# Attention and dense layer of a transformer block: own and neighbouring probabilities in one block, first tiles without a neighbour, a split start, and `w_out` scaled by ScalarE

## The chip, the cores and the metric

The kernel runs on one core of one Trainium2 chip. The metric is the device time of a run in microseconds. A profiled execution of the same program gives the trace from which all rows below come; its span is the time from the first to the last instruction on the core.

## What is computed

Three stages follow each other: attention with sinks and a sliding window, a dense layer with a SoLU and a normalisation, and a layer of 8 experts of which each token uses one.

```
B, H, S, D = 4, 8, 768, 64;  n_sink, window = 4, 128
scores = q @ k.T / sqrt(D)
keep   = (pos_k < n_sink) | ((0 <= pos_q - pos_k) & (pos_q - pos_k < window))
a      = softmax(where(keep, scores, -1e9));   x = a @ v            # 3072 tokens x 512
h      = x @ w_in (512 x 1024)
solu   = h * softmax(h)
ln     = (solu - mean) / sqrt(var + 1e-6) * g_ln
x2     = ln @ w_out (1024 x 512)
e      = argmax(x2 @ w_gate)                                         # 8 experts
out    = gate[e] * (relu(x2 @ w1[e]) @ w2[e])
```

## The kernel before

The 3072 tokens are 24 tiles of 128. A batch has NQ = 6 tiles. Since the window is as wide as a tile, tile a needs its own 128 keys, the 128 keys of its neighbour a - 1, and 4 sink keys: WIN = 260 columns of scores a head, in the order neighbour, sinks, own. The first tile of a batch (a = 0, 6, 12, 18) has no neighbour; its neighbour's columns are masked.

Every operand of a product is split into a high part (fp32r) and the rest, so that three products (hh, hl, lh) stand for one: `KH`/`KL` for keys, `WIH`/`WIL` for w_in, `WOH`/`WOL` for w_out, `xTh`/`xTl` for the transposed attention output, `LTh`/`LTl` for the transposed, normalised `ubuf`.

All five engines run a list of instructions in a fixed order, written out by hand in one `iteration(t, ...)` function for each engine; semaphores tie them together. Iteration t works on attention tile a = t + 1, on the first dense product of tile t (m1, 24 products into `HB`) and on the second one of tile t - 1 (m2, 48 products into `XB`). In one iteration:

- TensorE: m1 in three pieces with `qk` (scores of one pair of heads, into `S`) between them, then `flip` (transposes of probabilities into the PSUM bank `PT`) between pieces of m2, then `flip_sinks`, `pv` (products of `pts` with the values `vt`), `flip_solu` 0, `sinks`, `flip_solu` 1 (transposes of `ubuf` into `HB`), and `qk` of the next tile's first pair. m1 of the next tile waits for `LTl`, since it overwrites `HB`.
- VectorE: `mask_scores` (adds the mask, takes the row's extreme into `nmax`), `invert` (reciprocal of the sum of exponentials, `rinv`), `half_max`, `solu`, the statistics of the normalisation, `split_q_low` (low part of the queries `qs`), `lT_lower` (`LTl`), `x_low` (`xTl`). In iteration 0 and 1 also the work on w_out.
- ScalarE: exponentials (`exps`), copies out of PSUM (`move_pt`: `PT` to `pts`), the high parts (`split_k_high`, `split_q_high`, `in_high`, `out_high`), `solu_exp`.
- GpSimd (POOL): `normalise` (multiplies `prob` by `rinv`), `split_low` (`KL`), `copy_sinks`, `norm_solu` (a power, a one-element product, then `ubuf` in two halves), `send_row`.
- SyncE (SP) issues the loads in a fixed order, and waits in it: V1 (`load_v(1, 1)`) waits until the products of tile 0 are done.

w_out is scaled with g_ln ahead of its split, and w_gate is folded through it (`wprime`): its product with w_outT, which is loaded into a spare part of the key tiles (`parked`).

Of the kernel before, what the change touches and what calls it, by code (L numbers as in the profile page):

```python
# [16 lines left out]
P = 128  # L17
# [3 lines left out]
def pipeline_kernel(nc, kT, qT, v, vsink, w_in, w_out, w_outT, g_ln, w_gate, w1, w2, out,  # L21
# [20 lines left out]
    KCOL = P + NQ * STEP  # L42
# [19 lines left out]
    with ctx:  # L62
# [31 lines left out]
        mask = sb(one, "mask", [P, NMASK, WIN], BF16)  # L94
        attn_end = nc.sbuf_base
# [40 lines left out]
        wso.append(nc.alloc_sbuf_tensor_at("wso1", [P, F], F32, offset=raw_row0))  # L136
# [30 lines left out]

        k_in = [sem(f"k_in{i}") for i in range(2)]
# [16 lines left out]
        normed = sem("normed")  # L185
        transposed = sem("transposed")
        pt_out = sem("pt_out")
        weighted = sem("weighted")
# [8 lines left out]
        w_high = sem("w_high")  # L197
        w_low = sem("w_low")
        wo_in = [sem(f"wo_in{i}") for i in range(2)]
# [3 lines left out]
        wp_flip = sem("wp_flip")  # L203
        w_scaled = sem("w_scaled")
# [46 lines left out]
        def masks_made(i):  # L251

            return 4 + 4 * (i + 1) + min(i + 1, 2)
# [12 lines left out]
        def window_of(i):  # L266

            return bass.ds(i * STEP, WIN)
# [3 lines left out]
        def _(sp):  # L272
            def load_k(a, par):

                if a >= 2:
                    sp.wait_ge(k_low, a - 1)
# [29 lines left out]
            load_kq(0, 0)  # L306
            load_v(0, 0)
            for c in range(DC):
                sp.dma_start(wst[c][:, :], w_in[P * c:P * c + P, :]).then_inc(wst_in[c], 16)
            load_vs(0, True)  # L310
            load_kq(1, 1)
# [3 lines left out]
            def load_out(k):  # L315

                if k >= 2:

                    sp.wait_ge(wo_low, k - 1)
                sp.dma_start(wso[k % 2][:, :].rearrange("p (j n) -> p j n", j=2),  # L320
                             w_out[2 * P * k:2 * P * k + 2 * P, :].rearrange("(j p) n -> p j n", p=P)).then_inc(wo_in[k % 2], 16)

            load_out(0)
            load_out(1)
# [59 lines left out]
        def _(pool):  # L384
# [8 lines left out]
            def make_mask(i):  # L393
# [15 lines left out]
                pool.wait_ge(pool_const, n + 3)

                if i == 0:
                    pool.memset(own[:, 0:n_sink] if n_sink else sinks, 0.0 if n_sink else MASKED).then_inc(pool_const, 1)
                elif i == 1:
                    pool.memset(prev[:, 0:n_sink] if n_sink else sinks, 0.0 if n_sink else MASKED).then_inc(pool_const, 1)
                else:
                    pool.memset(sinks, 0.0 if n_sink else MASKED).then_inc(pool_const, 1)
                if i <= 1:
                    pool.wait_ge(pool_const, n + 4)
                    pool.memset(sinks, MASKED).then_inc(pool_const, 1)
# [20 lines left out]
            def split_low(a, par, i):  # L440

                pool.wait_ge(k_high, a + 1)
                cols = bass.ds(P + i * STEP, STEP)
# [45 lines left out]
            def iteration(t, par, i, att, moe, row, ahead=None):  # L489
# [3 lines left out]
                if att:  # L493
# [8 lines left out]
                    if second:  # L502
                        out_low(0)
# [1003 lines left out]
```

## Time and profile before

| | us |
|---|---|
| median of 3 runs | 890.19 (889.38 to 891.42) |
| the profiled execution | 890.03 |
| its span | 888.3 |
| TensorE busy | 833.9 (94%) |
| ScalarE busy | 465.8 (52%) |
| VectorE busy | 458.8 (52%) |
| GpSimd busy | 371.7 (42%) |

A busy time is the sum of an engine's instructions over the whole span; it doesn't tell which engine a stage waits for. Attention and dense layer run from the start to about 500 us, the experts after that; the change touches only the first part.

### The profile page before, as it was taken

The numbers are of one execution on the slowest core, as the hardware profiler recorded it, in microseconds if no ns is written. First come the engines' busy times: TensorE is split into PE (matmuls) and PEld (weight loads), VectorE is DVE, ScalarE is ACT, GpSimd is POOL, SyncE is SP. The second block draws the span as 40 slices with busy tenths as digits, with TensorE's granted clock in tenths as the row PEclk, the third lists the DMA queues.
The fourth block names the chain that finished last, engine by engine and source line by source line (L and its number), as shares of the span: only waits on it lengthen the run. The fifth ranks groups of instructions, "written<-read, shape, count | busy, mean of one in ns | idle before, by whom it ended". The sixth has DMA issues, their size and how long they took to land.

```text
span 888.3 us, 17276 instructions
## 1 busy us (share of the span) xinstructions
PE 833.9 (94%) x5349; PEld 710.8 (80%) x5350; DVE 458.8 (52%) x1553; ACT 465.8 (52%) x1063; POOL 371.7 (42%) x498
## 2 busy tenths in 40 slices
PE   3899999999999999999997479999999999999995
PEld 2679888999888999888996458888888888887884
DVE  4776677776677776776776541232321412345220
ACT  5665666665666665666654243342432633556221
POOL 5875655556655556555543403030040400307100
PEclk9899999999999999999999679999999999999998
DMA  9742343332334223433105294161251711634110
GB/s 277 208 110 62 81 112 94 86 73 73 89 98 113 74 73 73 106 88 82 26 24 202 72 339 169 40 223 47 70 195 36 233 36 42 224 111 139 47 38 21
DMA packets 39022, 95.63 MB, mean 108 GB/s; under 512 B 5677, under 2 KB 7725, under 8 KB 38960
## 3 DMA queue, kind: packets, MB, share of 16 engines
q1 hardware_dynamic: 30624, 74.62, 30.0%
q0 software_dynamic: 4160, 12.61, 3.6%
q10 hardware_dynamic: 4176, 7.63, 3.1%
q8 instruction: 31, 0.51, 0.3%
q14 instruction: 31, 0.25, 0.1%
HBM read 80.14 MB, written 15.76 MB: 108 GB/s over the span
## 4 chain that ended last, share of the span: by engine, by line
PE 80%; DVE 5%; ACT 5%; issue 3%; POOL 2%; DMA 2%; SPq 1%; ACTq 1%; POOLq 0%; DVEq 0%
PE XB L1303 15%; PE HB L1431 14%; PE HB L1277 14%; PE bank L1453 12%; PE bank L1457 6%; PE bank L1241 3%; PE bank L1441 3%; PE bank L1226 2%; PE bank L1243 2%; PE bank L1227 2%; DVE LTl L925 2%; PE HB L1318 2%; PE bank L1216 2%; PE bank L1217 2%; ACT LTh L655 2%
## 5 line engine op out<-in xcount | busy, mean ns | idle before, releaser
L450 POOL TENSOR_SCALAR prob<-prob,rinv 128x260 f32<-128x260 f32 x192 | 91.2, 487 | 173.9 <-DVE rinv L874 173.9
L562 POOL DMA_INDIRECT out<-yr,ids x28 | 28.3, 1011 | 225.6 <-issue 225.3
L605 ACT ACTIVATE prob<-prob,nmax 128x260 f32<-128x260 f32 x192 | 96.8, 507 | 42.8 <-DVE nmax L857 41.0
L1187 DVE TENSOR_TENSOR hTl<-bank,hTh 128x512 fp32r<-128x512 f32 x56 | 38.0, 689 | 152.8 <-ACT hTh L821 149.8
L539 POOL TENSOR_TENSOR WL<-est,WH 128x1024 fp32r<-128x1024 f32 x24 | 58.5, 2465 | 71.1 <-ACT WH L685 71.0
L816 ACT ACTIVATE hbuf<-HB 128x512 f32<-128x512 f32 x56 | 33.4, 596 | 85.1 <-PE HB L1431 85.1
L613 ACT COPY pts<-bank 128x512 f32<-128x512 f32 x96 | 55.9, 582 | 41.7 <-PE bank L1227 41.4
L857 DVE CUSTOM_DVE_ANT_0 prob<-bank,mask 128x260 f32<-128x260 f32 x192 | 74.6, 425 | 4.2 <-PE bank L1217 3.0
L1019 DVE TENSOR_TENSOR WL<-est,WH 128x1024 fp32r<-128x1024 f32 x40 | 50.2, 1287 | 51.4 <-ACT WH L685 51.2
L925 DVE TENSOR_TENSOR LTl<-HB,LTh 128x512 fp32r<-128x512 f32 x48 | 33.1, 689 | 84.3 <-ACT LTh L655 84.3
L685 ACT CAST WH<-est 128x1024 fp32r<-128x1024 f32 x64 | 63.2, 1046 | 21.6 <-issue 12.7
L834 ACT ACTIVATE yr<-bank,gates 128x512 f32 x28 | 19.3, 689 | 103.7 <-PE bank L1457 103.7
L1216 PE MATMUL bank<-KH,qs 128*128 128x260 f32 x192 | 57.9, 322 | 10.7 <-DVE qs L976 10.5
L1453 PE MATMUL bank<-WH,hTh 128*128 128x512 f32 x224 | 64.2, 409 | 0.0
L1431 PE MATMUL HB<-WH,x2h 128*128 128x512 f32 x224 | 62.3, 400 | 1.6 <-DVE x2l L1170 1.6
L1431 PE MATMUL HB<-WL,x2h 128*128 128x512 f32 x224 | 62.2, 400 | 0.0
L1453 PE MATMUL bank<-WL,hTh 128*128 128x512 f32 x224 | 62.0, 399 | 0.0
L1431 PE MATMUL HB<-WH,x2l 128*128 128x512 f32 x224 | 61.7, 397 | 0.0
L444 POOL TENSOR_TENSOR KL<-kraw,KH 128x1056 fp32r<-128x1056 f32 x24 | 59.2, 2466 | 4.7 <-ACT KH L592 4.1
L1303 PE MATMUL XB<-WOL,LTh 128*128 128x260 f32 x384 | 60.2, 291 | 0.0
L1303 PE MATMUL XB<-WOH,LTl 128*128 128x260 f32 x384 | 60.2, 290 | 0.0
L1277 PE MATMUL HB<-WIH,xTh 128*128 128x512 f32 x192 | 54.0, 403 | 4.3 <-DVE LTl L925 4.1
(169 smaller groups left out, 2085.2 us busy)
## 6 DMA issues: line engine op xcount, KB each, us to landing
est<-w SPq DMA_DIRECT2D x64, 512.0 KB, 5.0
kraw<-kT SPq DMA_DIRECT2D x48, 264.0 KB, 4.3
qraw<-qT SPq DMA_DIRECT2D x48, 256.0 KB, 5.0
xs<-routed ACTq DMA_DIRECT2D x29, 257.0 KB, 2.7
vt<-v SPq DMA_DIRECT2D x24, 256.0 KB, 3.1
routed<-padrow SPq DMA_DIRECT2D x8, 257.0 KB, 3.4
wst<-w_in SPq DMA_DIRECT2D x4, 512.0 KB, 6.8
wso<-w_out SPq DMA_DIRECT2D x4, 512.0 KB, 6.7
```

The source lines that it names most:

```text
L444: pool.tensor_tensor(KL[:, :, cols], kraw[par][:, :, :], KH[:, :, cols], ALU.subtract).then_inc(k_low, 1)
L450: pool.tensor_scalar(prob[:, h, :], prob[:, h, :], rinv[:, h:h + 1], 1.0, ALU.mult, ALU.mult).then_inc(normed, 1)
L539: pool.tensor_tensor(WL[par][:, c, :], est[c][:, :], WH[par][:, c, :], ALU.subtract).then_inc(ew_lowp, 1)
L605: act.activation(prob[:, h, :], prob[:, h, :], ACT.Exp, bias=nmax[:, h:h + 1], scale=-1.0, accum_out=esum[:, h, 0:1]).then_inc(exped, 1)
L613: act.copy(pts[:, p, :], PT[:, :]).then_inc(pt_out, 1)
L685: act.copy(WH[par][:, c, :], est[c][:, :]).then_inc(ew_high, 1)
L857: dve.tensor_tensor_reduce(out=prob[:, h, :], in0=S[h % 2][:, 0:WIN], in1=mask[:, min(i, NMASK - 1), :], scale=-SCALE, scalar=3e38, op0=AL ...
L1216: pe.matmul(S[h % 2][:, 0:WIN], qs[par][:, h, :], KH[:, h, window_of(i)], start=True, stop=False)
L1277: op = pe.matmul(HB[:, n * DM:n * DM + DM], x[:, P * c:P * c + P], w[:, c, n * DM:n * DM + DM], start=(k, c) == ("hh", 0), stop=(k, c) == ...
L1303: op = pe.matmul(XB[:, n, 0:XH], x[:, P * c:P * c + P], w[:, c, n * XH:n * XH + XH], start=(k, c) == ("hh", 0), stop=(k, c) == ("lh", FC - 1))
L1431: op = pe.matmul(HB[:, n * DM:n * DM + DM], x[:, P * c:P * c + P], w[par][:, c, n * DM:n * DM + DM], start=(k, c) == ("hh", 0), stop=(k, c ...
L1453: pe.matmul(OT[:, :], hTh[:, P * f:P * f + P], w[:, DC + f // 2, (f % 2) * DM:(f % 2) * DM + DM], start=(j == 0 and k == "hh" and c == 0), ...
```

## The change

- **One block of probabilities.** A query at place i of its tile sees its own tile's keys up to i and its neighbour's keys above i. The two halves never fill the same column, so GpSimd adds the neighbour's probabilities to the own ones (`merged`), and TensorE transposes the sum once: two `flip` of 4 heads each, and not four of 2 heads with 2 blocks. There are still two products a head, of the merged block and of the neighbour's part. `keep_prev` (VectorE) makes the neighbour's part out of `PT` with a triangle `below`; `v_differ` (GpSimd) puts V(a-1) - V(a) in the place of V(a-1). Merged x V(a) + neighbour's part x (V(a-1) - V(a)) is the same sum as before.
- **First tiles without a neighbour** (`lone`): scores of 132 columns, no merge, no `keep_prev`, one product a head.
- **Tile 0 pair by pair**: its keys and queries are loaded, split and used for two heads at a time (`load_first`, `split_first_high`, `split_first_low`). Some memsets go.
- **w_out**: ScalarE scales while it makes `WOH` (`out_high`, 8 operations of 512), VectorE makes `WOL` with the scale again (`out_low`), for which GpSimd and VectorE were used before. There are now four buffers `wso`, so no load of w_out waits; w_outT and w_out are issued together behind V1. `wprime` multiplies the other way round (128 x 8 results), and `flip_wprime` and `take_wprime` go. GpSimd makes the last high part of w_in.
- VectorE waits with `split_q_low` until GpSimd has normalised `ubuf`.

```diff
+                    if not lone(t + 1):
+                        keep_prev(t + 1, 0)
...
+            def keep_prev(a, p):
...
+                dve.wait_ge(pt_out, 2 * a + p + 1)
+                heads = lambda x: x.rearrange("k (h q) -> k h q", h=4)
+                dve.tensor_tensor(heads(pts[:, 2 * p + 1, :]), heads(PT[:, :]),
+                                  below[:, None, :].to_broadcast([P, 4, P]), ALU.mult).then_inc(pt_prev, 1)
...
             def normalise(a, p):
 
+                pool.wait_ge(exped, H * a + 2 * p + 2)
+                both = slice(2 * p, 2 * p + 2)
+                if not lone(a):
+                    pool.tensor_tensor(prob[:, both, P + NS:WIN], prob[:, both, P + NS:WIN], prob[:, both, 0:P], ALU.add).then_inc(merged, 1)
+                    pool.wait_ge(merged, HP * paired(a) + p + 1)
                 pool.wait_ge(inverse, HP * a + p + 1)
                 for h in (2 * p, 2 * p + 1):
-                    pool.tensor_scalar(prob[:, h, :], prob[:, h, :], rinv[:, h:h + 1], 1.0, ALU.mult, ALU.mult).then_inc(normed, 1)
+                    pool.tensor_scalar(prob[:, h, P:WIN], prob[:, h, P:WIN], rinv[:, h:h + 1], 1.0, ALU.mult, ALU.mult).then_inc(normed, 1)
+
+            def v_differ(a, par):
+
+                pool.wait_ge(v_in[par], 16 * (a // 2 + 1))
+                pool.wait_ge(weighted, HP * a)
+                pool.tensor_tensor(vt[1 - par][:, :], vt[1 - par][:, :], vt[par][:, :], ALU.subtract).then_inc(v_step, 1)
...
             def flip(a, p):
...
-                for j in range(2):
-                    h = 2 * p + j
+                for j in range(4):
+                    h = 4 * p + j
                     pe.wait_ge(normed, H * a + h + 1)
-                    pe.transpose(PT[:, 2 * j * P:2 * j * P + P], prob[:, h, 0:P], ident[:, :])
-                    op = pe.transpose(PT[:, (2 * j + 1) * P:(2 * j + 2) * P], prob[:, h, P + NS:WIN], ident[:, :])
+                    op = pe.transpose(PT[:, j * P:j * P + P], prob[:, h, P + NS:WIN], ident[:, :])
                 op.then_inc(transposed, 1)
...
                 if att and i is not None:
+                    if moe:
+
+                        dve.wait_ge(lnp_step, LNP_STEPS * t + 4)
                     split_q_low(t + 2, par)
...
-            def scale_out(k):
+            def out_low(k):
 
-                dve.wait_ge(wo_in[k % 2], 16 * (k // 2 + 1))
+                dve.wait_ge(wo_high, 2 * k + 2)
                 for j in range(2):
                     f = 2 * k + j
+                    dve.scalar_tensor_tensor(WOL[:, f, 0:DM], wso[k][:, j * DM:j * DM + DM], gcol[:, f:f + 1],
+                                             WOH[:, f, 0:DM], ALU.mult, ALU.subtract).then_inc(wo_low, 1)
```

Where instructions stand now. On SP, the loads from w_outT on, in the list of the kernel before (`wso` is w_out, `parked` w_outT, `vt` V1, then come K2 and Q2, K3 and Q3):

```order
L320 DMA wso<-w_out 128x2x512
L320 DMA wso_54<-w_out 128x2x512
L327 DMA parked<-w_outT 128x4x256 x4
L297 DMA vt<-v 128x512
L278 DMA kraw<-kT 64x1056 x2
L286 DMA qraw<-qT 64x1024 x2
L278 DMA kraw<-kT 64x1056 x2
L286 DMA qraw<-qT 64x1024 x2
L320 DMA wso<-w_out 128x2x512
L320 DMA wso_54<-w_out 128x2x512
```

and in the list of the changed kernel:

```order
L326 DMA vt<-v 128x512 [waits weighted]
L357 DMA parked<-w_outT 128x4x256 x4
L359 DMA wso<-w_out 128x2x512 x3
L359 DMA wso_54<-w_out 128x2x512
L307 DMA kraw<-kT 64x1056 [waits k_low]
L307 DMA kraw<-kT 64x1056
L315 DMA qraw<-qT 64x1024 [waits q_low]
L315 DMA qraw<-qT 64x1024
```

V1 and its wait stood behind w_outT and half of w_out, and right ahead of K2; now they stand ahead of all of w_outT and w_out, and K2 behind them.

On VectorE, in each iteration from 2 on, from the reciprocal of the last pair to `LTl`, in the kernel before:

```order
L874 RECIPROCAL rinv<-rden 128x2 [waits normed,inv_step]
L914 BN_STATS lnst<-ubuf 128x6 [waits ln_step]
L916 BN_STATS lnst<-ubuf 128x6 [waits ln_step]
L917 TENSOR_SCALAR lnst<-lnst 128x1
L919 BN_AGGR lnst<-lnst 128x2 [waits ln_step]
L921 TENSOR_TENSOR lnst<-lnst 128x1 [waits ln_step]
L953 TENSOR_SCALAR lgst<-lgst 128x1 [waits gate_exp]
L955 COPY xrow<-tokid 128x1 [waits lg_step]
L956 RECIPROCAL xrow<-lgst 128x1
L976 TENSOR_TENSOR qs<-qraw,qs 64x1024 [waits q_high]
L925 TENSOR_TENSOR LTl<-HB,LTh 128x512 [waits lT_high]
```

and in the changed kernel (L938 is `keep_prev`):

```order
L930 RECIPROCAL rinv<-rden 128x2 [waits normed,inv_step]
L938 TENSOR_TENSOR pts<-bank,below 128x512 [waits pt_out]
L981 BN_STATS lnst<-ubuf 128x6 [waits ln_step]
L983 BN_STATS lnst<-ubuf 128x6 [waits ln_step]
...
L988 TENSOR_TENSOR lnst<-lnst 128x1 [waits ln_step]
L1020 TENSOR_SCALAR lgst<-lgst 128x1 [waits gate_exp]
L1022 COPY xrow<-tokid 128x1 [waits lg_step]
L1023 RECIPROCAL xrow<-lgst 128x1
L938 TENSOR_TENSOR pts<-bank,below 128x512 [waits pt_out]
L1043 TENSOR_TENSOR qs<-qraw,qs 64x1024 [waits q_high,lnp_step]
L992 TENSOR_TENSOR LTl<-HB,LTh 128x512 [waits lT_high]
```

One `keep_prev` stands ahead of the statistics, one ahead of `split_q_low`, and `split_q_low` has a wait more, for the normalised `ubuf`.

## Rows read from the trace of the kernel before

**Rows 1.** Busy time by stage; columns: stage, its length, then each engine's busy time

```profile
29.90:52.10 22.20, 21.30 (x133) 13.70 (x134) 16.55 (x50) 15.26 (x34) 18.27 (x22) 1.00 0.65 164
52.10:72.90 20.80, 19.87 (x158) 17.30 (x158) 13.78 (x50) 12.63 (x32) 15.55 (x19) 1.00 0.38 93
91.90:450.00 358.10, 355.25 (x2850) 321.65 (x2852) 253.28 (x1028) 233.15 (x646) 205.61 (x322) 1.00 0.34 83
```

**Rows 2.** Waits of TensorE over the span: total us, times, longest

```profile
PE HB L1277 <- DVE LTl L925: 4.1, 23, 0.6
PE bank L1226 <- POOL prob L450: 3.8, 5, 1.4
```

**Rows 3.** Timeline of TensorE, one tile; columns: start us, us, instruction, idle before

```profile
262.75 1.17 PE L1277 MATMUL HB<-WIH,xTh 128*128 128x512 f32 x4 [0.16 <-DVE LTl L925]
...
269.82 0.31 PE L1226 MATMUL bank<-ident,prob 128*128 128x128 f32 x1
...
273.02 0.27 PE L1227 MATMUL bank<-ident,prob 128*128 128x128 f32 x1
273.13 0.27 PE L1226 MATMUL bank<-ident,prob 128*128 128x128 f32 x1
...
277.60 0.45 PE L1241 MATMUL bank<-pts,vt 128*64 128x128 f32 x4
...
279.55 0.66 PE L1318 MATMUL HB<-ident,ubuf 128*128 128x128 f32 x4
279.96 0.65 PE L1257 MATMUL bank<-sinkpT,vs 128*128 128x128 f32 x4
280.44 0.62 PE L1318 MATMUL HB<-ident,ubuf 128*128 128x128 f32 x4
280.82 0.36 PE L1216 MATMUL bank<-KH,qs 128*128 128x260 f32 x1
...
281.70 1.17 PE L1277 MATMUL HB<-WIH,xTh 128*128 128x512 f32 x4 [0.16 <-DVE LTl L925]
```

**Rows 4.** Timeline of VectorE, same tile

```profile
273.86 0.68 DVE L914 BATCH_NORM_STATS2 lnst<-ubuf 128x6 f32<-128x512 f32 x1
274.45 0.68 DVE L916 BATCH_NORM_STATS2 lnst<-ubuf 128x6 f32<-128x512 f32 x1
...
275.41 0.16 DVE L921 TENSOR_TENSOR lnst<-lnst 128x1 f32<-128x1 f32 x1
...
275.93 1.22 DVE L976 TENSOR_TENSOR qs<-qraw,qs 64x1024 fp32r<-64x1024 f32 x1
280.86 0.69 DVE L925 TENSOR_TENSOR LTl<-HB,LTh 128x512 fp32r<-128x512 f32 x1 [3.71 <-ACT LTh L655]
```

**Rows 5.** Timeline of GpSimd, same tile, and one row near 466 us

```profile
274.04 0.95 POOL L450 TENSOR_SCALAR prob<-prob,rinv 128x260 f32<-128x260 f32 x2 [1.90 <-DVE rinv L874]
...
276.33 0.95 POOL L469 TENSOR_SCALAR pw<-lnst,pw 128x1 f32<-128x1 f32 x1
277.39 1.52 POOL L473 TENSOR_SCALAR ubuf<-ubuf,pw 128x512 f32<-128x512 f32 x2
...
466.00 0.27 POOL L469 TENSOR_SCALAR pw<-lnst,pw 128x1 f32<-128x1 f32 x1
```

**Rows 6.** Parts 5 and 6 of the page: busy us, mean ns; for the load, us to landing

```profile
L1019 DVE TENSOR_TENSOR WL<-est,WH 128x1024 fp32r<-128x1024 f32 x40 | 50.2, 1287 | 51.4 <-ACT WH L685 51.2
...
L444 POOL TENSOR_TENSOR KL<-kraw,KH 128x1056 fp32r<-128x1056 f32 x24 | 59.2, 2466 | 4.7 <-ACT KH L592 4.1
...
vt<-v SPq DMA_DIRECT2D x24, 256.0 KB, 3.1
```

**Rows 7.** The start: loads issued by SP, ScalarE's split of K2, one stage

```profile
28.54 0.35 SPq L297 DMA_DIRECT2D vt<-v  x1
...
34.48 1.07 ACT L592 CAST KH<-kraw 128x1056 fp32r<-128x1056 f32 x1
...
21.00:22.50 1.50, 1.07 (x4) 0.58 (x4) 0.73 (x1) 0.74 (x1) 1.43 (x3) 0.65 1.08 385
```

More of the change, by code:

```diff
@@ L94, in pipeline_kernel @@
         mask = sb(one, "mask", [P, NMASK, WIN], BF16)
+        below = sb(one, "below", [P, P], BF16)
         attn_end = nc.sbuf_base
@@ L165, in pipeline_kernel @@
         XB = ctx.enter_context(nc.psum_tensor("XB", [P, 2, 512], F32))
+        first_in = [sem(f"first_in{i}") for i in range(HP - 1)]
         k_in = [sem(f"k_in{i}") for i in range(2)]
@@ L197, in pipeline_kernel @@
         w_high = sem("w_high")
+        w_last = sem("w_last")
         w_low = sem("w_low")
-        wo_in = [sem(f"wo_in{i}") for i in range(2)]
+        wo_in = [sem(f"wo_in{i}") for i in range(FC // 2)]
         wo_high = sem("wo_high")
@@ L251, in masks_made, with lone, loads, split @@
         def masks_made(i):
-            return 4 + 4 * (i + 1) + min(i + 1, 2)
+            return 4 + sum((4, 5, 4)[:i + 1])
+        def lone(a):
+            return a % NQ == 0
+        def loads(a):
+            return a // 2 + a % 2
+        def split(a, p=HP - 1):
+            return a + HP if a > 0 else p + 1
+        def keys_split(a, p=HP - 1):
+            return p + 1 if a == 0 else HP + min(p, 1) + 1 if a == 1 else HP + 1 + a
+        def paired(a):
+            return a - -(-a // NQ)
         SINK_STEPS = 3
@@ L912, in solu @@
                     invert(t + 1, 3)
+                    if not lone(t + 1):
+                        keep_prev(t + 1, 0)
                 dve.wait_ge(ln_step, at + 1)
@@ L1047, in iteration @@
                     half_max(t, 0)
+                if t == 1:
+                    out_low(2)
                 if att:
@@ L1055, in iteration @@
                     solu_max(t)
+                if t == 1:
+                    out_low(3)
                 if att:
@@ L1060, in iteration @@
                     position(t - 2, par)
+                if second:
+                    out_low(0)
                 if att and at == 0:
@@ L1068, in iteration @@
                     weigh(t - 2, par)
+                if att and not lone(t + 1):
+                    keep_prev(t + 1, 1)
                 if last:
@@ L1072, in iteration @@
                     weigh(t - 1, 1 - par)
-                if second:
-                    scale_out(2)
                 if att and i is not None:
+                    if moe:
+                        dve.wait_ge(lnp_step, LNP_STEPS * t + 4)
                     split_q_low(t + 2, par)
                 if second:
-                    scale_out(3)
-                if first:
-                    for c in range(DC):
-                        in_low(c)
-                if second:
-                    take_wprime()
+                    out_low(1)
                 if moe:
@@ L1353, in iteration @@
                 if att:
-                    flip(a, 0)
                     qk(a, 2, par, i)
```

390 lines of the change are left out of this document (211 added, 179 removed).

## The prediction

> **What bounds the kernel now.** I read the view by stages first [rows 1]: from 91.9 to 450 us TensorE is busy for 355.25 of 358.1 us, while VectorE, ScalarE and GpSimd are at 253, 233 and 206. The waits of TensorE say the same [rows 2]: over the whole attention stage it lost 4.1 us to `LTl` in 23 tiles and 3.8 us to normalised probabilities. So in this stage TensorE's own instruction count is the time, as long as no other engine falls behind it. The timeline of one tile shows how much room the others have [rows 3]: m1 begins at 262.75 and the next at 281.70, a period of 18.95 us. Transposes of probabilities follow each other by 0.11 us (273.02, 273.13). After m1 ends (269.82 is the first transpose behind it) TensorE needs 9.7 us until it comes to the transposes of `ubuf` at 279.55. The only wait of the tile is 0.16 us for `LTl` at 281.70. Before 91.9 us there are two tiles of 22.2 and 20.8 us [rows 1], with the weights of the dense layer in them.
>
> **What the change removes from TensorE.** A tile transposes 8 blocks and not 16: 8 x 0.108 = 0.87 us, half of it ahead of the end of m1 and half behind it. Attention tile a = 6, 12 and 18 (and 0) has no neighbour, so 16 of its 32 products with `pts` go too; the 32 take 1.95 us from 277.60 to 279.55, some 0.2 of it lead, so half is another 0.87. Its score products get 132 columns and not 260. No row has that shape; the four sink products with 128 columns take 0.48 us (279.96 to 280.44), 0.12 each. Four of 260 columns lie between 280.82 and 281.70 with a lead and the 0.16 wait, so they are under 0.18. I cost the narrower ones at nothing, since the 128-wide row isn't clearly cheaper; the bounds are 0 and 0.06 us saved for each of 16.
>
> **What it adds behind TensorE, on a normal tile.** The chain that could take the gain back runs from the end of m1 over VectorE and GpSimd to `ubuf`.
> - `keep_prev` 0 stands right ahead of the statistics at 273.86 [rows 4]. It reads 512 elements of PSUM; the PSUM subtraction at 280.86 with as many takes 0.69, and operations of that length follow by 0.59 (273.86, 274.45), so I count 0.6. The sum that GpSimd waits for (275.41) moves to 276.0.
> - `split_q_low` (275.93, 1.22 us) now waits until `ubuf` is normalised. In the rows of before, GpSimd's one-element product at 276.33 takes 0.95 us beside it, and 0.27 at 466.00, in the tile that has no `split_q_low` [rows 5]. So 0.68 comes back: `ubuf` begins at 277.39 + 0.6 - 0.68 = 277.3 and is done at 278.8. TensorE now comes for it at 279.55 - 0.43 = 279.1. No wait. `split_q_low` then fills 278.9 to 280.1, and `LTl`, which starts at 280.86 - 0.43 = 280.4, is not late: 0.3 us of cover. Gone, each 0.1 us costs 0.1 a tile.
> - `keep_prev` 1 takes the place of `split_q_low`: from 275.93 + 0.6 = 276.5 to 277.2. The products begin at 277.60 - 0.43 = 277.2, and the third pair, the first that needs it, 0.87 later. Covered by 0.8 us. `keep_prev` 0 is done at 274.5, 2.7 us ahead of its use.
> - GpSimd: `KL` is a sum of two tensors of 1056 elements in 2.47 us [rows 6], 2.3 ns an element, so merging 256 elements is 0.6 to 0.75; two scalings of 260 take 0.95 and two of 512 (the `ubuf` row at 277.39) 1.52, so two of 132 some 0.65. A pair costs 1.4 and not 0.95 [rows 5, 6]. The merge doesn't wait for the reciprocal, so the last pair still ends near 274.99 (274.04 + 0.95). For the first flip, heads 2 and 3 are ready about when TensorE comes, and this has no cover: it is the thinnest place. `v_differ` (512 elements, 1.2 us) sits in GpSimd's idle time of over 1 us ahead of the first pair; its V lands 3.1 us after the previous tile's products, when GpSimd is still at `KL`.
>
> The Trainium skill, GPSIMD Engine Reference, Specifications, says that GpSimd shares its SBUF interfaces with VectorE, with contention for instructions of VectorE with two SBUF inputs. The 0.95 against 0.27 agrees. By that rule `keep_prev`, which has one input in PSUM, would disturb no one, and the two `out_low` of tile 1 would.
>
> So a normal tile saves 0.87, and there are 18 from a = 3 to 23: 15.7. In the 3 lone ones TensorE comes 0.87 earlier still, while `split_q_low` ends no earlier: `LTl` is about 0.5 late, and 1.2 is left of 1.74: 3.7. **Sum of the steady part: -19.3.**
>
> **What it does at the start.** Three things help: tile 0 starts after the first pair's keys; it has half of the products; `w_out` no longer passes VectorE twice. I let the first product's lead shrink in the chain of pairs, since w_in, v and the sinks are now issued behind twelve small loads and K1 and Q1. The first tile's products ended before 28.54, when SP issued V1, which waits for them [rows 7]. I take 25, an estimate (bounds 22 and 28.5).
>
> But SP's order has changed behind that V1: before, K2 was issued right behind it, and ScalarE split it at 34.48. Now the four w_outT and the four w_out come between, 8 x 512 KB = 4.2 MB. At 385 GB/s (21.0 to 22.5, where such loads ran) that is 11 us. K2 had landed by 34.48, under 6 us after V1's issue; I take 5 for this, so 25 + 5 + 11 = 41. `split_k_high(2)` stands on ScalarE ahead of the exponentials of pairs 1 to 3 of tile 1 and of `solu_exp(0)`; VectorE, GpSimd and TensorE's first flip all stand behind those. From the split at 34.48 to m1 of tile 1 at 52.1 it was 17.6 us; 41 + 17.6 = 58.6, less some 0.6 for the flips and `wprime`: 58, **+5.9**. TensorE will stand for over 5 us there.
>
> Tile 1 (20.8 us): `out_low` 2 and 3 are now VectorE's, four operations that are half of an L1019 (1287 ns, [rows 6]), so 2.6 us. The first pair of them stands ahead of `invert` 1, whose result the first flip needs; the second waits for ScalarE's last two scalings, and m2 waits for it. I get 1.0 us at the flip and 2.9 more at m2, less 0.9 for the transposes: **+3.0**. Bounds: 0, if all hides, and 5.
>
> **Sum.** -19.3 + 5.9 + 3.0 = -10.4. The profiled execution took 890.03 us with a span of 888.3, and is within 0.2 us of the median of 890.19, so 879.7 for it and **879.8** for the median.
>
> **Rivals.**
> - The start loses nothing (0.2): m1 of tile 1 is at 52 to 55. Tile 0 ends at 22 or before, and the 4.2 MB run faster than 385 GB/s. For it: tile 0 has half of the work, in pairs, and the loads are wide. Against: SP handles its list in order, and V1 stands ahead of them. 890.2 - 19.3 + 0 to 3: 871 to 874.
> - The steady gain is halved (0.15). Thin covers (0.3 at `LTl`, none at the first flip) break by 0.4 us a tile: 18 x 0.4 = 7: 887.
> - Slower (0.1): GpSimd's merge of two strided heads costs more than the 0.6 to 0.75. What goes over it is a wait at the first flip of each of 18 tiles. It decides at 10.4 / 18 = 0.58 over, a merge of 1.3 us; at 1.5 it gives 18 x 0.76 = 13.7, so 893. For it: 2.3 ns an element is from one long row only. Against: that row is already GpSimd's slow kind.
> - The mechanism as told, 0.55. Its own range is 875 to 885: 3 us for the 25, 2 for tile 1, 2 for the covers.
>
> **How the numbers follow.** The range takes both neighbours: 869 to 889. A measurement of this kernel tells 0.2%, 1.8 us, from no change. Faster than 888.4: all of the first case, the first rival, most of the second: 0.84. Within: 0.06. Slower than 892: 0.10.
>
> **What would show it.** Right: period near 18.08 in normal tiles; GpSimd's one-element product at 0.27 in all of them; `split_q_low` ending ahead of `LTl`; `KH` of tile 2 waiting for a DMA until about 41; m1 of tile 1 at 58 and of tile 2 at 82. Wrong: first transposes that wait for GpSimd in every tile, `ubuf` later than TensorE, or a start without that wait for K2.

## The result, and the profile after

| | before | after |
|---|---|---|
| median of 12 runs each | 891.0 | 895.72 (892.4 to 898.73) |
| ratio | | 1.0057, 95% interval 1.0043 to 1.0072 |
| profiled execution, its span | 890.03, 888.3 | 896.57, 894.6 |

The changed kernel is slower by 0.57%, where 1.2% faster was forecast. Stages of the kernel after, as [rows 1] has them of before (stage, length, busy time of TensorE, its weight loads, VectorE, ScalarE, GpSimd, granted clock, DMA share, GB/s):

```profile
27.90:66.10 38.20, 29.11 (x158) 26.02 (x158) 17.43 (x47) 12.78 (x32) 16.93 (x33) 0.69 0.63 183
66.10:92.80 26.70, 20.88 (x141) 18.65 (x141) 18.85 (x56) 13.84 (x34) 14.91 (x22) 0.87 0.27 63
91.90:450.00 358.10, 353.68 (x2730) 313.62 (x2729) 287.32 (x1102) 221.59 (x634) 269.94 (x413) 1.00 0.33 87
```

Iteration 0 takes 38.2 us and not 22.2, iteration 1 26.7 and not 20.8, and in both the granted clock is below 1.00, as nowhere in [rows 1]. m1 of tile 1 begins at 66.10 (52.11 before), of tile 2 at 92.84 (72.88), of tile 23 at 477.25 (471.39). So the span's +6.3 is made of +14.0 in the start, +6.0 in tile 1, -14.1 in the 21 tiles after it, and +0.4 in what follows. The forecast had +5.9, +3.0 and -19.3: each of the three terms missed to the same side.

The start. SP's list and ScalarE's split of K2, as in [rows 7], then the load rate (stage rows as above):

```profile
26.11 0.34 SPq L326 DMA_DIRECT2D vt<-v  x1
26.49 2.63 SPq L357 DMA_DIRECT2D parked<-w_outT  x4
29.16 3.35 SPq L359 DMA_DIRECT2D wso<-w_out  x4
32.56 1.33 SPq L307 DMA_DIRECT2D kraw<-kT  x2
...
45.62 1.07 ACT L635 CAST KH<-kraw 128x1056 fp32r<-128x1056 f32 x1 [13.68 <-DMA kraw<-kT]
...
23.00:26.00 3.00, 2.35 (x15) 1.66 (x13) 2.97 (x2) 3.00 (x5) 3.00 (x3) 1.00 0.00 0
26.00:30.00 4.00, 3.23 (x11) 2.69 (x10) 4.00 (x5) 0.98 (x2) 3.47 (x6) 1.00 0.71 196
30.00:34.00 4.00, 4.00 (x12) 3.23 (x12) 1.66 (x8) 1.10 (x4) 2.46 (x4) 1.00 0.97 308
34.00:38.00 4.00, 4.00 (x25) 3.48 (x24) 1.24 (x5) 0.00 (x0) 0.00 (x0) 1.00 1.06 388
```

K2 was late as forecast, by more: for the 3 us ahead of V1's issue the queues moved nothing, and the rate of 385 GB/s by which the forecast counted was reached only after 34 us. K2 landed at 45.6 and not at 41. TensorE meanwhile (start, length, instruction, idle before):

```profile
37.25 3.63 PE L1418 MATMUL XB<-wg,parked 128*128 128x8 f32 x32
40.74 0.62 PE L1308 MATMUL bank<-ident,prob 128*128 128x128 f32 x2
50.40 0.83 PE L1308 MATMUL bank<-ident,prob 128*128 128x128 f32 x2 [9.04 <-POOL prob L491]
...
51.90 6.83 PE L1418 MATMUL XB<-wg,parked 128*128 128x8 f32 x32
...
75.69 0.68 PE L1308 MATMUL bank<-ident,prob 128*128 128x128 f32 x2 [2.64 <-POOL prob L491]
...
79.89 2.07 PE L1392 MATMUL XB<-WOH,LTh 128*128 128x260 f32 x8 [3.04 <-issue]
```

The same 32 products of `wprime` take 3.63 us at 37 and 6.83 at 52: the clock stood at 0.50, its lower level of 1.2 GHz, from 44 to 64 us. In the stage from 40 to 44 us it reads 0.60. That is a term that the forecast didn't have. In tile 1 the first flip waits 2.64 us and m2 3.04, and m2 then starts with 2.07 us for 8 products that take 1.12 later, again at the lower level.

The steady tiles, as [rows 3] (TensorE), [rows 4] (VectorE, with two rows ahead of them that turned out to matter) and [rows 5] (GpSimd) of before:

```profile
447.39 0.96 PE L1308 MATMUL bank<-ident,prob 128*128 128x128 f32 x4
...
452.99 0.60 PE L1308 MATMUL bank<-ident,prob 128*128 128x128 f32 x4
...
459.17 1.17 PE L1366 MATMUL HB<-WIH,xTh 128*128 128x512 f32 x4 [0.16 <-DVE LTl L992]
```

```profile
444.23 0.62 DVE L1014 TENSOR_SCALAR onehot<-iota,lgst 128x8 bf16<-128x8 f32 x1
444.77 0.42 DVE L913 CUSTOM_DVE_ANT_0 prob<-bank,mask 128x260 f32<-128x260 f32 x1
...
451.62 0.67 DVE L938 TENSOR_TENSOR pts<-bank,below 128x512 f32<-128x512 f32 x1
...
456.59 1.22 DVE L1043 TENSOR_TENSOR qs<-qraw,qs 64x1024 fp32r<-64x1024 f32 x1 [1.66 <-POOL ubuf L520]
458.33 0.69 DVE L992 TENSOR_TENSOR LTl<-HB,LTh 128x512 fp32r<-128x512 f32 x1 [0.52 <-ACT LTh L705]
```

```profile
446.41 0.73 POOL L487 TENSOR_TENSOR prob<-prob 128x256 f32<-128x256 f32 x1 [0.77 <-ACT prob L655]
447.24 0.73 POOL L491 TENSOR_SCALAR prob<-prob,rinv 128x132 f32<-128x132 f32 x2
...
454.67 0.27 POOL L516 TENSOR_SCALAR pw<-lnst,pw 128x1 f32<-128x1 f32 x1
```

GpSimd's merge of the first pair in the same tile, and the first of the two VectorE rows in another tile of the changed kernel (m1 at 459.17) and in the kernel before:

```profile
444.07 0.74 POOL L487 TENSOR_TENSOR prob<-prob 128x256 f32<-128x256 f32 x1
...
462.65 0.23 DVE L1014 TENSOR_SCALAR onehot<-iota,lgst 128x8 bf16<-128x8 f32 x1
...
266.23 0.23 DVE L947 TENSOR_SCALAR onehot<-iota,lgst 128x8 bf16<-128x8 f32 x1
```

Most is as forecast: the merge takes 0.73, the one-element product 0.27, `split_q_low` is done 0.5 us ahead of `LTl`, `keep_prev` takes 0.67. But the period is 18.43 (440.74 to 459.17) where 18.08 was forecast. A wait hides in the first row: the second flip's four transposes take 0.60, the first's 0.96, since the fourth needs head 3, which GpSimd finishes at 447.97. TensorE's rows in the list of waits, as in [rows 2], don't show this one, as it lies within a group of instructions. The rows of its weight loads (total us, times, longest) do, with 27 waits, where before had 8 of 2.6 us together:

```profile
PEld bank L1308 <- POOL prob L491: 20.4, 27, 9.4
```

Head 3 is late because the mask of pair 1 is. It starts 4.03 us behind m1 (440.74 to 444.77), before 3.63 (262.75 to 266.38). All of that is `onehot`, the last operation of `choose` and the one right ahead of the mask: 0.62 us beside GpSimd's merge of pair 0, 0.23 before. It ends at 444.85, right behind the merge (444.81), and so it is in the other normal tiles; in the tile behind a lone one it ends with `v_differ` (169.68 and 169.65). The period follows it from tile to tile: `onehot` of 0.41, 0.61, 0.68 and 0.77 us goes with periods of 18.21, 18.42, 18.49 and 18.58. In the tile with m1 at 459.17 the merge is over ahead of `onehot` (461.18 to 461.91), `onehot` takes 0.23, and the period is 18.08, the forecast one.

### The profile page after: what moved, and what is told of

It is laid out like the page before. It is cut to its first block, busy times and chain, and to the rows that moved or that the text cites. A ratio compares the mean times of both kernels' runs of the same rounds, so it can differ in the third digit from the quotient of the medians.

```text
span 894.6 us, 16973 instructions
## 1 busy us (share of the span) xinstructions
PE 825.6 (92%) x5117; PEld 702.4 (79%) x5118; DVE 489.1 (55%) x1591; ACT 439.8 (49%) x1024; POOL 431.1 (48%) x600
## 4 chain that ended last, share of the span: by engine, by line
PE 80%; DVE 4%; DMA 4%; ACT 4%; SPq 3%; issue 3%; ACTq 1%; POOL 0%; DVEq 0%; POOLq 0%
PE XB L1392 15%; PE HB L1514 14%; PE HB L1366 14%; PE bank L1536 11%; PE bank L1540 6%; PE bank L1308 3%; PE bank L1524 3%; PE bank L1332 3%; PE bank L1330 3%; PE bank L1296 2%; PE HB L1407 2%; PE bank L1297 2%; DVE LTl L992 1%; DMA est<-w 1%; DMA kraw<-kT 1%
## 5 line engine op out<-in xcount | busy, mean ns | idle before, releaser
L655 ACT ACTIVATE prob<-prob,nmax 128x260 f32<-128x260 f32 (+1 forms) x192 | 93.4, 489 | 63.0 <-DVE nmax L913 63.0
L582 POOL TENSOR_TENSOR WL<-est,WH 128x1024 fp32r<-128x1024 f32 x24 | 58.5, 2462 | 72.7 <-ACT WH L740 72.6
L491 POOL TENSOR_SCALAR prob<-prob,rinv 128x132 f32<-128x132 f32 x192 | 71.0, 383 | 40.1 <-DVE rinv L930 32.3
L487 POOL TENSOR_TENSOR prob<-prob 128x256 f32<-128x256 f32 x80 | 58.9, 736 | 52.9 <-ACT prob L655 52.6
L913 DVE CUSTOM_DVE_ANT_0 prob<-bank,mask 128x260 f32<-128x260 f32 (+1 forms) x192 | 70.2, 401 | 6.3 <-PE bank L1297 4.9
L890 ACT ACTIVATE yr<-bank,gates 128x512 f32 x28 | 19.3, 689 | 103.2 <-PE bank L1540 103.2
L1296 PE MATMUL bank<-KH,qs 128*128 128x260 f32 (+1 forms) x192 | 56.3, 314 | 13.6 <-DVE qs L1049 6.8
L480 POOL TENSOR_TENSOR KL<-kraw,KH 128x1056 fp32r<-128x1056 f32 (+2 forms) x28 | 60.0, 2145 | 17.6 <-ACT KH L635 13.9
L1392 PE MATMUL XB<-WOH,LTh 128*128 128x260 f32 x384 | 56.1, 290 | 4.4 <-issue 3.0
L1540 PE MATMUL bank<-WH,hTl 128*128 128x512 f32 x224 | 56.9, 396 | 0.5 <-DVE hTl L1267 0.5
```

What stands on the lines that cost most here:

```text
L480: pool.tensor_tensor(KL[:, heads, cols], kraw[par][:, heads, :], KH[:, heads, cols], ALU.subtract).then_inc(k_low, 1)
L487: pool.tensor_tensor(prob[:, both, P + NS:WIN], prob[:, both, P + NS:WIN], prob[:, both, 0:P], ALU.add).then_inc(merged, 1)
L491: pool.tensor_scalar(prob[:, h, P:WIN], prob[:, h, P:WIN], rinv[:, h:h + 1], 1.0, ALU.mult, ALU.mult).then_inc(normed, 1)
L655: act.activation(prob[:, h, scored(a)], prob[:, h, scored(a)], ACT.Exp, bias=nmax[:, h:h + 1], scale=-1.0, accum_out=esum[:, h, 0:1]).then ...
L913: dve.tensor_tensor_reduce(out=prob[:, h, scored(a)], in0=S[h % 2][:, scored(a)], in1=mask[:, min(i, NMASK - 1), scored(a)], scale=-SCALE, ...
L1296: pe.matmul(S[h % 2][:, scored(a)], qs[par][:, h, :], KH[:, h, window_of(i)], start=True, stop=False)
```

## The experiments

All ratios are to runs of the kernel before on the same chip. "m1 of tile 1" is the start's length, "steady" goes from m1 of tile 2 to m1 of tile 23 (398.5 us before, 384.4 after).

| kernel | median, before beside it | ratio, 95% interval | m1 of tile 1 | tile 1 | steady |
|---|---|---|---|---|---|
| before | | | 52.1 | 20.8 | 398.5 |
| after | 895.72, 891.0 | 1.0057 (1.0043 to 1.0072) | 66.1 | 26.7 | 384.4 |
| e10, before with the new `wprime` | 894.3, 890.5 | 1.0042 (1.0028 to 1.0055) | 58.5 | 20.1 | 398.5 |
| e2, 8-column filler | 900.25, 889.37 | 1.0127 (1.0103 to 1.0151) | 72.4 | 26.2 | 383.7 |
| e5, old `wprime` | 895.88, 890.45 | 1.0063 (1.0045 to 1.0082) | 66.4 | 27.8 | 383.2 |
| e12, e5 with a wide filler | 894.13, 889.25 | 1.0062 (1.0043 to 1.0081) | 64.5 | 28.0 | 383.2 |
| e1, K2 ahead of w_outT | 890.43, 889.37 | 1.0014 (0.9996 to 1.0032) | 63.3 | 26.6 | 384.1 |
| e6, and V1 without a wait | 886.05, 890.45 | 0.9957 (0.9943 to 0.9971) | 55.7 | 26.2 | 383.7 |
| e7, e6 with the old `wprime` | 886.23, 890.45 | 0.9942 (0.9924 to 0.9961) | 56.3 | 28.0 | 383.3 |
| e3, `out_*` 2, 3 in iteration 0 | 889.84, 889.37 | 1.0010 (0.9993 to 1.0027) | 64.7 | 21.8 | 384.8 |
| e4, mask ahead of `choose` | 890.34, 889.37 | 1.0016 (1.0003 to 1.0029) | 65.5 | 26.5 | 380.2 |
| e8, e7 with e3 and e4 | 881.75, 890.45 | 0.9901 (0.9885 to 0.9918) | 59.0 | 23.9 | 380.3 |
| e9, all repairs, other places | 872.8, 890.5 | 0.9794 (0.9771 to 0.9817) | 52.3 | 21.3 | 381.8 |
| e11, e9 with the sinks first | 873.15, 890.5 | 0.9799 (0.9766 to 0.9831) | 52.0 | 21.3 | 381.9 |

**K2's place in the list (e1).**

```diff
             load_v(1, 1)
+            load_kq(2, 0)
             for c in range(DC):
                 dst = parked[:, 4 * c:4 * c + 4, SPARE:SPARE + F // 4]
...
-            load_kq(2, 0)
             load_kq(3, 1)
```

> Changed kernel, with the loads of K2 and Q2 moved ahead of the four w_outT and four w_out, right behind V1 (SP's list alone). In the changed kernel K2 landed at 45.6 us, TensorE stood 9.0 us ahead of the second half of the first flip, and m1 of tile 1 began at 66.1. If K2's place in the list is the cause: K2 is issued at 26.5 and lands by 32, ScalarE's split of it no longer waits, the 9.0 us go, TensorE keeps its clock (the second half of wprime took 6.8 us against 3.6 for the first), and m1 of tile 1 begins at 52 to 54. Whole kernel: 895.7 - 13 = 883, so 8 us faster than before. Rival: the load queue as a whole is what is late (w_outT now lands 3 us later and wprime waits for it instead): m1 of tile 1 at 57 to 60, whole kernel 888 to 890. Rival: the start isn't on the path of the end: 895.

ScalarE split K2 at 32.1 without a wait and the 9.0 us went, but the start grew shorter by 2.8 us only. The start came out later than in both theories:

```profile
40.86 6.79 PE L1418 MATMUL XB<-wg,parked 128*128 128x8 f32 x32 [3.14 <-DMA parked<-w_outT]
```

w_outT is now what TensorE waits for, and after those 3.1 us the clock is down for nearly 20 us of gapless work (0.50 from 44 to 60 us), which the expectation didn't have. Something other than the wait for K2 holds the clock down.

**A filler for the idle time, narrow and wide (e2, e12).** If TensorE's idleness takes the clock down, repeating `wprime`'s first half there should keep it up.

```diff
                 if second:
-                    wprime(0, FC // 2)
+                    for _ in range(3):
+                        wprime(0, FC // 2)
+                    wprime(0, 2)
```

> Changed kernel, with TensorE's first half of wprime computed three times over and two eighths of it once more, ahead of the first flip of iteration 0: the same numbers into the same place, only to keep TensorE at work in the 9.0 us in which it waits for K2. K2 is as late as before. If the idle time took the clock down and the lower clock costs time of its own: granted clock stays at 1.0 from 40 to 64 us, the second half of wprime takes 3.6 us and not 6.8, and m1 of tile 1 begins at 62.5 to 63.5 and not at 66.1 (no earlier, since the second flip then waits for GpSimd until 57.0 and the flip of ubuf for GpSimd until 60.2). Whole kernel 892.7. Rival: products of 8 columns don't hold the clock, or it falls for another reason: no change or, since the filler itself then runs at half speed, later: 895.7 to 897.

> The changed kernel with the old form of wprime, and its first half computed three times over with a quarter once more: TensorE issues products of 256 columns from 37.5 to 50.2 us, where it otherwise waits for K2. It is the repeated first half again, with wide products in place of 8-column ones. If the clock follows what the products stream, and not only whether TensorE is issuing: granted clock 1.0 from 36 to 60 us (it fell at 40 us with the 8-column filler, and at 44 us in the wait without any filler), the second half of wprime takes 3.6 us and not 4.5. m1 of tile 1 is then at 65 to 66 (66.4 without the filler), as VectorE makes LTl late there. If the clock falls for the length of the stage or for the late K2: 0.5 from about 44 us here too.

The stages of e2, then of e12 (length, TensorE busy, granted clock, DMA share, GB/s):

```profile
36.00:40.00 4.00, 4.00 (x33) 0.87 1.07 362
40.00:44.00 4.00, 4.00 (x21) 0.50 1.04 235
44.00:48.00 4.00, 4.00 (x21) 0.50 1.01 229
```

```profile
36.00:40.00 4.00, 4.00 (x19) 1.00 1.07 398
40.00:44.00 4.00, 4.00 (x21) 1.00 1.04 231
44.00:48.00 4.00, 4.00 (x20) 1.00 1.04 234
```

In e2 TensorE has no gap, and the clock falls all the same and stays down for 30 us. The filler then runs at the lower level itself and overshoots K2, hence 900, later than the 897 of the second theory. In e12 the engine is just as busy with products of 256 columns, and the clock stays at 2.4 GHz until 56 us (m1 of tile 1, at 64.5, then waits for VectorE as in e5, below). This is the pair that settles the clock: it is the 8-column form that lets it fall. What about the form does it is not shown: with few columns goes a weight load ahead of each short product (weight loads take 4.00 us of 4 in e2 from 40 to 44 us, 1.66 in e12), and no run has one without the other. The Trainium skill, TensorE: Matmul & The Clock Gate, Part 1, says that the clock goes by how busy the engine has been of late. By that rule e2 should have kept it, if busy is what the profile calls busy; the trace of e2 disagrees, with 4.00 us busy of 4.00 at 0.50.

**The new `wprime` alone in the kernel before (e10).** The forecast counted this part as a small gain, "less some 0.6 for the flips and `wprime`".

```diff
-                    op = pe.matmul(XB[0:E, r // 2, (r % 2) * (F // 4):(r % 2) * (F // 4) + F // 4], wg[:, c, :],
-                                   parked[:, 4 * c + r, SPARE:SPARE + F // 4],
+                        op = pe.matmul(XB[:, 0, f * E:f * E + E], parked[:, 4 * c + r, at:at + P], wg[:, c, :],
```

> The kernel BEFORE, with one part of the change alone: the new form of wprime (128 x 8 results, w_outT as the stationary operand), in the same four places, without take_wprime and flip_wprime. If 8-column products take the clock down by themselves: the granted clock, 1.0 from 30 us on in the kernel before, falls to 0.5 near 40 us, each piece costs 3.4 us and not 1.8, m1 of tile 1 is at 56 to 59 and not at 52.1, whole kernel 3 to 6 us slower than before. If they don't (they stand between flips and scores here, in pieces of 1.8 us): the clock holds, m1 of tile 1 at 52, tile 1 0.4 us shorter, whole kernel 0 to 1 us faster.

```profile
36.72 1.85 PE L1319 MATMUL XB<-wg,parked 128*128 128x8 f32 x16
...
40.42 3.42 PE L1319 MATMUL XB<-wg,parked 128*128 128x8 f32 x16
...
58.54 1.17 PE L1267 MATMUL HB<-WIH,xTh 128*128 128x512 f32 x4 [0.15 <-DVE LTl L924]
```

One piece of 16 at full speed, three at half (40.42, 44.58, 48.74): m1 of tile 1 comes 6.4 us later, and the kernel before becomes slower by 3.8 us. That one part by itself makes the kernel 0.4% slower. m1 of tile 23 is 5.8 later and the span 2.5 longer, so 3.3 us come back behind the attention stage (in e2 too: 414.4 us from there to the end, before 416.9); what gives them back stays open.

**Old `wprime` in the changed kernel (e5).** With `take_wprime`, `flip_wprime` and the routing constants ahead of iteration 0.

```diff
-                        op = pe.matmul(XB[:, 0, f * E:f * E + E], parked[:, 4 * c + r, at:at + P], wg[:, c, :],
+                        op = pe.matmul(XB[0:E, r // 2, (r % 2) * (F // 4):(r % 2) * (F // 4) + F // 4], wg[:, c, :],
+                                       parked[:, 4 * c + r, SPARE:SPARE + F // 4],
```

> Changed kernel, with the kernel before's form of wprime put back: wg is the stationary operand and w_outT streams, 16 products of 256 columns a half's eighth rather than 8-column products, with take_wprime and flip_wprime, and the routing constants made ahead of iteration 0. K2 is as late as in the changed kernel. The run with the repeated first half showed that TensorE's granted clock falls to 0.5 at about 40 us and stays there for 30 us although the engine issued 8-column products without a pause. If the narrow products hold the clock down: the clock still falls in the wait for K2 (TensorE idle from 41 to 50), but comes back within a few us of the 256-column products, and m1 of tile 1 is at 61 to 63; whole kernel 891. If the form doesn't matter and only the idle time does: 66 and 895.7. If the wait for K2 covers everything up to the second flip: 64 to 65, 894.5.

A miss: no gain. The clock came back as expected (the second half of `wprime` takes 4.50 us, not 6.83), but TensorE then waited 2.80 us for `LTl`: VectorE stood 2.06 us in the new wait of `split_q_low`, and then did `out_low` 1 (1.42) and `take_wprime` (1.38) first. From ScalarE's split of K2 to m1 of tile 1 it is 20.2 us here (46.26 to 66.42) and in e12 (44.23 to 64.45), against 20.5 in the changed kernel (45.62 to 66.10). So in the changed kernel VectorE's list is nearly as late as the lower clock makes TensorE, and mending one alone gives nearly nothing.

**Loads without a standstill (e6, e7).** V1 waits for the products of tile 0 though nothing has used its buffer.

```diff
-                if a >= 1:
+                if a >= 2:
                     sp.wait_ge(weighted, HP * a)
```

> Changed kernel, new form of wprime, with two edits in SP's list: V1 no longer waits for the products of tile 0 (nothing has used that buffer), and K2 and Q2 come right behind it, ahead of w_outT and w_out. In the changed kernel the loads stood still from 22.3 to 26.1 us for that wait. K2 should land at 27 to 28, w_outT at 33, so that TensorE waits for no load in iteration 0. If the late loads were all of it: m1 of tile 1 at 52, whole kernel 882. If the 8-column products take the clock down by themselves: it falls about 3 us after wprime begins (near 40), stays at 0.5 to the products with v, and m1 of tile 1 is at 55 to 57: 886.

> The kernel with the two edits of SP's list (V1 without a wait, K2 ahead of w_outT) and the kernel before's form of wprime together. If the 8-column products are what takes the clock down: granted clock 1.0 from 36 to 64 us, m1 of tile 1 at 51 to 53, some 4 us ahead of the same kernel with the new form, whole kernel 881 to 883. If the form doesn't matter: the same as that kernel.

e6 gave 55.7 and 886, as told for the 8-column products: V1 issued at 15.9, no load of iteration 0 waited for, and still 3.6 us more than the kernel before, with the clock at 0.50 from 40 to 52. e6 is the changed kernel with two edits in a list, and it beats the kernel before. e7 had the clock at 1.00 from 36 to 56 us, but m1 of tile 1 came at 56.3 and not at 51 to 53, and the whole kernel took 886.23, no less than e6. That is the time which the second theory had, "the form doesn't matter", though for another reason. VectorE in e7:

```profile
50.49 1.22 DVE L1044 TENSOR_TENSOR qs<-qraw,qs 64x1024 fp32r<-64x1024 f32 x1 [2.05 <-POOL ubuf L521]
51.75 2.42 DVE L1071 SCALAR_TENSOR_TENSOR WOL<-wso,gcol,WOH 128x512 fp32r<-128x512 f32 x2
54.09 1.38 DVE L1079 COPY padrow<-XB 8x512 f32<-8x512 f32 x2
55.51 0.69 DVE L993 TENSOR_TENSOR LTl<-HB,LTh 128x512 fp32r<-128x512 f32 x1
```

It stands 2.05 us in the new wait of `split_q_low`, and then does 5 us of work ahead of the `LTl` that TensorE wants. `out_low` takes 2.42 beside GpSimd's `v_differ`, 1.41 alone.

**`out_high` and `out_low` 2 and 3 (e3).** Moved into iteration 0: `out_high` 1 and 2 behind `split_q_high`, 3 at the end; `out_low` 1 ahead of `keep_prev` 1, 2 and 3 behind `split_q_low`. On VectorE:

```diff
-                if t == 1:
-                    out_low(2)
...
-                if t == 1:
-                    out_low(3)
...
                 if second:
-                    out_low(1)
+                    out_low(2)
+                    out_low(3)
```

> Changed kernel, with the third and fourth out_high (ScalarE) and out_low (VectorE) moved from iteration 1 into iteration 0, where both engines wait; same work, same loads. If they are what makes tile 1 long (26.7 us from m1 to m1 against 20.8 before): the first flip of tile 1 waits 1.3 us and not 2.6, m2 of tile 0 waits for nothing and keeps the clock, and m1 of tile 2 follows m1 of tile 1 by 20.5 to 22; m1 of tile 1 stays at 66 to 67. Whole kernel 895.7 - 5 = 890.7. Rival: split_wprime, not out_low, holds VectorE up there, and the start's lateness is what m2 waits for: 25 to 26.7, whole kernel 894 to 896.

Right: tile 1 takes 21.8, the flip waits 1.32, m2 waits for nothing and its products take 1.12 from the first on. Of the 6.0 us that tile 1 had lost, 5 were these four operations' places.

**Mask ahead of `choose` (e4).**

```diff
+                if att:
+                    mask_scores(t + 1, 1, at)
                 if row and moe:
                     choose(t - 2)
-                if att:
-                    mask_scores(t + 1, 1, at)
```

> Changed kernel, with one pair of steps exchanged on VectorE: mask_scores of pair 1 ahead of choose, in every iteration from 2 on. In a normal tile the first flip has taken 0.96 us for four transposes that need 0.6 (0.11 apart), since heads 2 and 3 are normalised 0.36 us late, and the period was 18.43 to 18.45 where 18.08 was predicted. If the chain mask, exponential, merge, scaling is what is late (mask_scores stands ready 0.8 us ahead of its turn): first flip 0.6, period 18.08, 18 tiles x 0.36 = 6.5 us: whole kernel 889.2. Rival: GpSimd, and not the chain ahead of it, is the limit (its previous pair, v_differ): no change, 895.7. Rival: choose, now later, makes rank or the gate late: slower than 896.

TensorE's first flip in e4, then VectorE's mask:

```profile
441.99 0.65 PE L1308 MATMUL bank<-ident,prob 128*128 128x128 f32 x4
```

```profile
438.65 0.43 DVE L913 CUSTOM_DVE_ANT_0 prob<-bank,mask 128x260 f32<-128x260 f32 x1 [0.95 <-PE bank L1297]
```

The flip takes 0.65, the period is 18.09 (435.38 to 453.47), and VectorE now waits for the scores rather than they for it. Normal tiles gained 0.35; 380.2 us over the 21 tiles against 384.4, -4.2 and not -6.5, as the first and the last of them became longer (18.62 and 18.63). In those two `onehot` takes 0.79 and 0.80, beside the merge of a pair, and in normal tiles 0.23: the exchange also moved `onehot` away from the merge. So e4 by itself doesn't tell whether the mask's place or the longer `onehot` cost the 0.35. The tile of the changed kernel with a period of 18.08 does: its mask stands behind `choose` too.

**All of it (e8, e9, e11).** e8 put the edits together where they had been tried:

> All repairs at once: V1 without a wait, K2 ahead of w_outT, the old form of wprime, out_high and out_low 2 and 3 in iteration 0, and mask_scores of pair 1 ahead of choose. If the terms add up: m1 of tile 1 at 52 to 53 (start +0 to +1 against the kernel before), tile 1 19.5 to 21, steady tiles 18.08: span 870 to 872, whole kernel 871 to 874, 0.98 of the kernel before. If ScalarE and VectorE have no room for out_high and out_low in an iteration 0 that no longer waits: m1 of tile 1 at 55, whole kernel 875.

A miss but for the steady tiles: VectorE had four `out_low` and `take_wprime` ahead of `LTl`, and m1 of tile 1 waited 5.13 us for it, at 59.0. e9 uses the idle times that this trace shows: three `out_high` ahead of `move_pt` 0, two `out_low` ahead of `mask_scores` 3, `take_wprime` behind `keep_prev` 1 (there VectorE stood for 2 us), `out_low` 3 behind `invert` 0 of iteration 1, and half of w_out loaded ahead of w_outT.

```diff
             load_v(1, 1)
+            load_kq(2, 0)
+            load_out(0)
+            load_out(1)
...
                     exps(t + 1, 2)
+                    if second:
+                        out_high(0)
+                        out_high(1)
+                        out_high(2)
...
                     invert(t + 1, 2)
+                    if second:
+                        out_low(0)
+                        out_low(1)
                     mask_scores(t + 1, 3, at)
```

> The merged kernel with these repairs: V1 without a wait, SP's list V1, K2, Q2, half of w_out, w_outT, the rest; the old form of wprime, with take_wprime right behind the second keep_prev of iteration 0, where VectorE stands for 2 us (in the kernel with all repairs so far VectorE went through out_low and take_wprime ahead of LTl, and TensorE waited 5.1 us for LTl); three out_high in ScalarE's idle time ahead of move_pt 0, two out_low in VectorE's ahead of mask_scores of pair 3, the others in gaps; split_wprime in two steps; mask_scores of pair 1 ahead of choose. If these idle times take the work: m1 of tile 1 at 52.5 to 53.5, tile 1 20 to 21 us, steady tiles 18.1, whole kernel 872 to 874 (0.98). If VectorE still has too little room there: LTl late by 2 and the first flip of tile 1 by 2, 876 to 878.

872.8 us, 2.1% faster than the kernel before and, with e11 below, the fastest here. m1 of tile 1 is at 52.3 (+0.2 against before) with the clock at 1.00 from 36 to 72 us, tile 1 costs +0.5, and the steady part is -16.7. What that lacks of the forecast -19.3 is in two tiles: tile 2 takes 20.25 us (73.56 to 93.81, with the clock at 0.77 and 0.80 from 72 to 80 us), the last one 18.62.

e11 is e9 with this:

```diff
             load_kq(1, 1)
+            load_vs(0, True)
+            load_v(0, 0)
             for c in range(DC):
                 sp.dma_start(wst[c][:, :], w_in[P * c:P * c + P, :]).then_inc(wst_in[c], 16)
-            load_v(0, 0)
-            load_vs(0, True)
```

> As the kernel with all repairs in their places, with one more edit in SP's list: the sinks' values and V0 ahead of w_in. In the changed kernel ScalarE stood 2.8 us for vsraw (22.3) with move_pt, the three high parts of w_in and xTh queued behind it, and m1 of tile 0 began at 27.9. If that wait sets it: sinks' values land by 19, m1 of tile 0 begins at 25.5 to 26.5, and the whole kernel is 1.5 to 2 us faster than without this edit. If w_in, now later, sets it: the same time.

m1 of tile 0 began 1 us earlier (27.23), and none of it was left: it then waited 0.73 us for `WIL` and 1.28 for w_outT. So the second theory, that the loads behind the moved ones set it, was right.

## Why the prediction was wrong

The mechanisms that it named are all in the trace. Their sizes, and three terms that it didn't have (a lower clock, VectorE's work ahead of the first `LTl`, an operation of VectorE slowed by the merge), decided the sign. In its sum, 890.03 - 10.4 is 879.6 and not 879.7, which changes nothing.

- **Steady part, forecast -19.3, measured -14.1.** Operation costs held: merge and two scalings 1.56 a pair with the gap between them (1.4 forecast), `keep_prev` 0.67 (0.6), and the lone tiles' 1.2 (17.75 against 19.13, 17.96 against 19.16, so 1.2 to 1.4). The failed step is "heads 2 and 3 are ready about when TensorE comes, and this has no cover: it is the thinnest place", costed at nothing. It cost 0.36 a tile. The forecast asked what the merge adds on GpSimd (0.2 net, as it hides the wait for the reciprocal) and not what it does to VectorE: `onehot` takes 0.62 beside it and 0.23 without, the mask of pair 1 stands behind that, and the period follows `onehot` one to one. With the merge in the chain and `onehot` at 0.23 the period was the forecast 18.08. e4 gave the time back by an exchange of two steps.
- **Start, forecast +5.9, measured +14.0.** "25 + 5 + 11 = 41" for K2 was 45.6: V1 at 26.1, and a rate that took until 34 us to come back to 385 GB/s. The rest is in "41 + 17.6 less some 0.6 for the flips and `wprime`": m1 of tile 1 came 20.5 us behind the split, not 17.0. Carrying 17.6 over assumed TensorE's clock of before, and VectorE's list of before ahead of `LTl`. The new `wprime` was costed by its count of products, as a small gain; in the kernel before it is a loss of 6.4 us at m1 of tile 1 (e10), and e2 against e12 shows that its form takes the clock down. The standstill of 9 us does so too (e5: 0.53 at 44 to 48), but later: from 40 to 44 us e5 reads 1.00 and the changed kernel 0.60. With the clock up, e5 and e12 still need 20.2 us. Less `take_wprime`, which the new form doesn't have, that is 18.8, an estimate. So of the 3.5 us over 17.0 some 1.8 are VectorE's list and 1.7 the clock. No run has the new form at the full clock, so this split isn't shown.
- **Tile 1, forecast +3.0, measured +6.0.** The wait at m2 was 3.04 (2.9 forecast). The flip's was 2.64, where 1.0 was forecast: its invert stands behind `split_wprime`, `half_max` and `out_low` 2 together. And at the lower clock m2's first 24 products took 5.3 us (79.89 to 85.21), where 24 take 2.9 later. e3 shows that the places of the four operations were the cause of 5 of the 6.0.
- **Rivals.** The second, thin covers that break by 0.4 us a tile, came out in the steady tiles, at the first flip and by 0.36; it had a chance of 0.15. The one called slower, a dear merge, was wrong: 0.73 us. The true way to slower was the forecast's own two early terms, grown 2.4 and 2 times to 20 us together, with three quarters of the steady gain. None of the rivals had a lower clock in it.

## What to carry to other kernels

Cost a matrix product by its shape as well as by its count: turning operands round so that few columns stream past a large stationary block may lower TensorE's clock for everything behind it, though the engine never pauses. When a step is added on one engine, look at what runs beside it on another: an operation there may become longer (0.23 to 0.62 us here) and delay a chain that it isn't part of. Moving that chain's head ahead of it, an exchange of two calls, gave back 0.35 us a tile. A wait in a load list stops all loads behind it, so ask of each whether its buffer has ever been used.

## What the runs showed of the hardware

- Under 8-column products the granted clock fell to 0.50 though the engine issued without a gap (e10: but for one of 0.42 us): in e2, e6 and e10 they begin at 36.2 to 36.7 us, the stage from 36 to 40 reads 0.87, 0.85 and 0.96, and the next ones 0.50. Transposes with 128 columns, which follow each other by the same 0.11 us, stand in every steady tile in groups of four between wider products, and there it reads 1.00.
- The granted clock reads 1.00 from 26 to 34 us, where m1's first 12 products take twice their later time:

```profile
27.88 2.05 PE L1366 MATMUL HB<-WIH,xTh 128*128 128x512 f32 x4 [0.77 <-ACT xTh L686]
...
34.00 1.09 PE L1366 MATMUL HB<-WIH,xTh 128*128 128x512 f32 x4
```

So early in a program the spacing of equal products tells more than that column. It also took most of what the split of tile 0 had gained: m1 began 2.0 us earlier than before (29.87) and ended at 37.25, where before it had ended at 36.95.
- VectorE's `onehot`, of 128x8 elements, takes 0.23 us alone. Where a GpSimd operation with two inputs is under way, it ends 0.03 to 0.04 us behind that operation, whose own time doesn't change: at 444.85 behind 444.81 (it took 0.62), at 115.27 behind 115.24 (0.77), at 169.68 behind 169.65 (0.41).
- While the keys and queries of tiles 2 and 3 (64 partitions a load) were moving, the rate was 225 to 240 GB/s (40 to 48 us); with w_outT and w_out (128 partitions) 388.
